# One bank for the first network's product from the second half tile on, and the second attention step in ten groups

**Trace summary.** One profiled execution on the slowest core, in us unless ns is written; L12 is line 12 of the kernel. 1 busy time (PEld: TensorE's weight loads), 2 busy tenths in 40 slices (PEclk: granted clock), 3 DMA queues, 4 the chain that ended last, 5 costly groups with the idle time before them and its releaser, 6 DMA issues.

```text
span 1031.8 us, 25002 instructions
## 1 busy us (share of the span) xinstructions
PE 1015.1 (98%) x11016; PEld 847.7 (82%) x11016; DVE 571.8 (55%) x1096; ACT 484.4 (47%) x849; POOL 10.0 (1%) x19
## 2 busy tenths in 40 slices
PE   9999999999999999999999999999999999999998
PEld 5598887887888788788888888888888888888887
DVE  6878859878787778743476354334334333333222
ACT  7754646656656665755766442232232232232122
POOL 1000000000000000000000000000000000000000
PEclk9999999999999999999999999999999999999999
DMA  9204015013212401301503120100000000000000
GB/s 348 77 11 177 3 51 180 11 34 116 91 33 72 136 17 49 93 2 34 184 31 92 62 91 15 47 1 31 31 1 31 31 1 1 31 1 1 31 1 31
DMA packets 30828, 58.85 MB, mean 57 GB/s; under 512 B 2368, under 2 KB 20672, under 8 KB 29312
## 3 DMA queue, kind: packets, MB, share of 16 engines
q1 hardware_dynamic: 30304, 56.47, 16.4%
q10 hardware_dynamic: 416, 0.79, 0.2%
HBM read 43.88 MB, written 13.37 MB: 55 GB/s over the span
## 4 chain that ended last, share of the span: by engine, by line
PE 58%; issue 0%; ACT 0%
PE bank L845 22%; PE acc L884 11%; PE hps L845 7%; PE acc L1560 7%; PE hps L1542 6%; PE hps L884 4%; PE bank L1410 0%; PE bank L1458 0%; PE bank L1484 0%; PE bank L1439 0%; PE bank L1466 0%; PE bank L1418 0%; PE hps L822 0%; PE hps L823 0%; PE acc L865 0%; PE bank L1501 0%
## 5 line engine op out<-in xcount | busy, mean ns | idle before, releaser
L753 ACT ACTIVATE g<-bank 128x512 f32<-128x512 f32 x72 | 43.2, 600 | 243.1 <-PE bank L845 129.7
L1542 PE MATMUL hps<-xh,w1h 128*128 128x512 f32 (+1 forms) x336 | 127.2, 379 | 4.9 <-ACT h_now L1124 2.4
L1560 PE MATMUL acc<-g1h,w2h 128*128 128x512 f32 (+1 forms) x336 | 124.9, 372 | 0.5 <-issue 0.5
L1542 PE MATMUL hps<-xl,w1h 128*128 128x512 f32 (+1 forms) x336 | 121.9, 363 | 0.0
L1560 PE MATMUL acc<-g1l,w2h 128*128 128x512 f32 (+1 forms) x336 | 121.8, 362 | 0.0
L1560 PE MATMUL acc<-g1h,w2l 128*128 128x512 f32 (+1 forms) x336 | 121.7, 362 | 0.0
L1542 PE MATMUL hps<-xh,w1l 128*128 128x512 f32 (+1 forms) x336 | 121.6, 362 | 0.0
L1142 ACT ACTIVATE g1h<-g 128x512 fp32r<-128x512 f32 (+1 forms) x112 | 64.0, 571 | 110.3 <-DVE g L1340 105.6
L1348 DVE TENSOR_TENSOR g1l<-g,g1h 128x512 fp32r<-128x512 f32 (+1 forms) x112 | 68.6, 613 | 48.1 <-ACT g1h L1142 47.7
L798 DVE TENSOR_TENSOR pr<-g,hps 128x512 f32<-128x512 f32 x36 | 24.8, 688 | 109.8 <-ACT g L753 109.8
L798 DVE TENSOR_TENSOR pr<-g,bank 128x512 f32<-128x512 f32 x36 | 24.7, 687 | 104.8 <-ACT g L753 104.8
(11 more groups left out here) (259 smaller groups left out, 2133.8 us busy)
## 6 DMA issues: line engine op xcount, KB each, us to landing
kqT<-kq SPq DMA_DIRECT2D x11, 1024.0 KB, 6.9
v_in<-v SPq DMA_DIRECT2D x6, 768.0 KB, 4.7
k_in<-k SPq DMA_DIRECT2D x6, 768.0 KB, 5.4
x2d<-x2s SPq DMA_DIRECT2D x18, 256.0 KB, 5.6
x2t<-x2d SPq DMA_DIRECT2D x6, 768.0 KB, 4.5
y<-y_t SPq DMA_DIRECT2D x22, 192.0 KB, 1.9
x2d<-prob SPq DMA_DIRECT2D x20, 192.0 KB, 2.6
v_in<-x2d SPq DMA_DIRECT2D x10, 384.0 KB, 3.3
```

What stands on the lines that cost most here:

```text
L753: act.activation(silu[:, f % 2, :], gps[f % 2][:, :], ACT.Silu).then_inc(e_silu, 1)
L1542: last = pe.matmul(bank_of_h(n, f)[:, 0:WIDTH[n]], wt[:, kk, P * f:P * f + P], xx[:, kk, COLS[n]], start=(kk == 0 and e == 0), stop=(kk == ...
L1560: last = pe.matmul(acc[j][:, 0:WIDTH[n]], wt[:, f, P * j:P * j + P], gg[:, f % 2, 0:WIDTH[n]], start=(f == 0 and e == 0), stop=(f == NF1 - ...
```

**Old kernel.**

| what | before |
|---|---|
| median of 3 runs | 1032.55 us (1032.52 to 1033.91) |
| profiled execution: its own time | 1033.63 us |
| profiled execution: span | 1031.8 us |
| TensorE busy | 1015.1 us (98%) |
| VectorE busy | 571.8 us (55%) |
| ScalarE busy | 484.4 us (47%) |
| granted TensorE clock, mean | 0.999 |

**Reference program.**

```python
k_n = k / (np.linalg.norm(k, axis=-1, keepdims=True) + 1e-06)
for t in range(S):
    kt, vt, bt = (k_n[:, :, t], v[:, :, t], beta[:, :, t, None])
    y[:, :, t] = np.einsum('bhd,bhde->bhe', q[:, :, t], state)
    v_old = np.einsum('bhde,bhd->bhe', state, kt)
    state = state + bt[:, :, :, None] * np.einsum('bhd,bhe->bhde', kt, vt - v_old)
...
h = x @ w_in
g = np.where(h >= 1, h, np.where(h <= -1, 0.0, (h + 1) ** 2 / 4))
x = g @ w_out
...
rms = np.sqrt(np.mean(x * x, axis=-1, keepdims=True) + 1e-06)
xn = x / rms * rms_g
gate = xn @ w_gate
out = (gate / (1 + np.exp(-gate)) * (xn @ w_val)) @ w_out2
```

**Modification.** The one bank for the product begins with block 15, the last of the first half tile, in place of block 31; the attention's fourth bank comes with the unit `GQ` of the second step in place of the third step. The second step's units are put down as the later steps' are: in nine groups of one to three units from the end of the inverse to place 171 of 192, and the two `GQ` together at place 100; before, each of them had a place of its own, up to place 163. The inverse of the third step begins after the group with its `GK` (place 134, before 140), and its steps follow each other at `w / 800` of the two tiles in place of `w / 480`. In every plan the last `g` of a tile now stands right behind its `h`.

```diff
--- before.py
+++ after.py
@@ -81,20 +81,6 @@
     return out + ([] if c else [(("vn", c, n), 9) for n in range(HALVES)])
 
 
-def solve(c):
-
-    out = [(kind, c, hf) for kind in ("up", "Z", "X") for hf in range(HALVES)]
-    if 0 < c < NSTEP - 1:
-        out += [("GK", c + 1, hf) for hf in range(HALVES)]
-    return out
-
-
-def serial(c):
-
-    last = ("KU", NSTEP - 1, HALVES - 1)
-    return [(kind, c, hf) for hf in range(HALVES) for kind in ("KS", "U", "QS", "PU", "KU") if (kind, c, hf) != last]
-
-
 NPIECE = NCHUNK * PIECES
 BESIDE = 20
 
@@ -149,7 +135,7 @@
             (18, ("U", 0, 1)), (21, ("QS", 0, 1)), (26, ("PU", 0, 1)), (30, ("KU", 0, 1))] +         [(38 + n, ("XT", 1, n)) for n in range(KD)] + [(40, ("XE", 1, n)) for n in range(KD)]
 
 
-SINGLE = 2 * NF1 - 1
+SINGLE = NF1 - 1
 LAST_BREAK = 81
 
 
@@ -159,13 +145,15 @@
     (ks0, u0, qs0, pu0, ku0), (ks1, u1, qs1, pu1, ku1) = halves
     out = [[("Z", c, 0), ("Z", c, 1)], [("X", c, 0), ("X", c, 1), ("vn", c, 0)], [("GK", c + 1, 0), ("GQ", c, 0)],
            [ks0, ("GK", c + 1, 1), ("vn", c, 1)], [u0, qs0], [ku0, pu0], [ks1, ("GQ", c, 1)], [u1, qs1], [pu1, ku1]]
+    if c == 1:
+        out[2], out[3], out[6] = [("GK", c + 1, hf) for hf in range(HALVES)], [ks0, ("vn", c, 1)], [ks1]
     last = [("GK", NSTEP, hf) for hf in range(HALVES)] + [("KU", NSTEP - 1, HALVES - 1)]
     return [[u for u in us if u not in last] for us in out]
 
 
 LEAD = 530
 DENSE = 480
-LAST = 0.91
+BESIDE_FIRST = 800
 
 
 def next_body(k, left):
@@ -178,32 +166,19 @@
     if k == 1:
         ev += [((done + n) / total, u) for n, u in second_half()]
         at = (done + 11.5) / total
-    turned = None
     for e, w in left:
         ev.append((at, e))
-        at += w / (DENSE if k > 1 else 1.3 * LEAD if at * total < 36 else LEAD if turned is None else 2.5 * LEAD)
-        if e == ("xd", k, 1):
-            turned = at
-    lead, last = turned, LAST - 0.02
-    us = solve(k) + serial(k) if k == 1 else []
+        at += w / (DENSE if k > 1 else 1.3 * LEAD if at * total < 36 else LEAD)
+    ev += [(at, ("up", k, hf)) for hf in range(HALVES)]
     if k == 1:
-        ev += [((done + 68 + 10 * hf) / total, ("GQ", k, hf)) for hf in range(HALVES)]
-    else:
-        ev += [(at, ("up", k, hf)) for hf in range(HALVES)]
-        groups = breaks(k)
-        begun = max(at * total + 1.5, 15)
-        for n, group in enumerate(groups):
-            place = round(begun + (LAST_BREAK - begun) * n / (len(groups) - 1))
-            ev += [(place / total, u) for u in group]
-            if ("GK", k + 1, HALVES - 1) in group:
-                begin_at = (place + 1) / total
-    begin = None if k == 1 or k + 1 == NSTEP else max(at, begin_at)
-    for n, u in enumerate(us):
-        ev.append((lead + (last - lead) * n / len(us), u))
-        if us[n - 1][0] == "X":
-            ev.append((lead + (last - lead) * (n + 0.5) / len(us), ("vn", k, us[n - 1][2])))
-        if u == ("GK", k + 1, HALVES - 1):
-            begin = max(at, lead + (last - lead) * (n + 1) / len(us))
+        ev += [(100 / total, ("GQ", k, hf)) for hf in range(HALVES)]
+    begun, last = (at * total + 1.5, NFF + 75) if k == 1 else (max(at * total + 1.5, 15), LAST_BREAK)
+    groups, begin = breaks(k), None
+    for n, group in enumerate(groups):
+        place = round(begun + (last - begun) * n / (len(groups) - 1))
+        ev += [(place / total, u) for u in group]
+        if ("GK", k + 1, HALVES - 1) in group:
+            begin = max(at, (place + 1) / total)
     rest = []
     if k + 1 < NSTEP:
         at = begin
@@ -212,7 +187,7 @@
                 ev.append((at, e))
             else:
                 rest.append((e, w))
-            at += w / DENSE
+            at += w / (BESIDE_FIRST if k == 1 else DENSE)
     ev.sort(key=lambda x: x[0])
     out = []
     for e in [e for n in tiles for e in ffn(n)]:
@@ -221,8 +196,9 @@
                 out.append(ev.pop(0)[1])
             done += 1
         if e == ("h", k, NF1 - 1):
-            out += [("XE", k + 1, n) for n in range(KD)]
-        out.append(e)
+            out += [("XE", k + 1, n) for n in range(KD)] + [e, ("g", k, NF1 - 1)]
+        elif e != ("g", k, NF1 - 1):
+            out.append(e)
     return out + [e for _, e in ev], rest
 
 
@@ -252,9 +228,9 @@
 
 
     out, held, at, count = {}, [None] * NPSUM, 0, NBANK
-    for k, u in [(k, u) for k, plan in enumerate(PLANS) for u in plan]:
-        if k == 2 and count == NBANK:
-            count, at, held[NBANK] = NBANK + 1, 0, (("h", 1, NF1 - 2), 0)
+    for u in [u for plan in PLANS for u in plan]:
+        if u == ("GQ", 1, 0):
+            count, at, held[NBANK] = NBANK + 1, 0, (("h", 0, NF1 - 2), 0)
         if u[0] in ("piece", "first"):
             held[NBANK + 2 + (u[2] if u[2] < NPIECE - 2 else 1 - u[2]) % KD] = (u, 0)
             continue
```

**Forecast.** TensorE was taken to set the end of the second half tile, though idle 4.7 of 45 us there. Gains of 3.5 + 0.7 us less a 2 us loss gave 2.2 us less, 1030.3 us, range 1027.6 to 1033.4.

**After the run.** Run time stayed within half a per cent, up by 0.31%.

The changed kernel is slower: 1035.84 us, the median of 22 runs (1034.42 to 1040.52), against 1032.75 us for the kernel before (22 runs, 1031.35 to 1035.26). The ratio is 1.0031, with a 95% interval of 1.0022 to 1.0040.

A forecast was written before the change was run, and what follows sets the result against it.

The forecast's parts named there:

- the third step's inverse, made denser: Half tile: the denser inverse of the next step makes VectorE later at the loop's uncovered products; no separate size given.
- the waits between the attention units: Second half tile: most short TensorE waits of successive attention units go, about 3.5 us of 4.7 us idle.
- fewer switches between large and small products: Second half tile, TensorE: a little gained from fewer such switches, 0.5 to 1 us, 0.7 in the total.
- Spreading: Units spread over the whole half tile, leaving some six network units for a unit's evictions; part of the 3.5 us.
- the loop through the single bank: Half tile's start and after its last attention group: copy chain exceeds TensorE's pace for some eight products, about 2 us lost.
- the sum: Whole kernel: 3.5 + 0.7 us gained, 2 us lost, so 2.2 us less, 1030.3 us.
- The slower outcome that the prediction named: Half tile: ScalarE and VectorE pace all sixteen products, 0.4 us over each, 1034.5 us; chance of slower 0.15.
- the tiles behind are already full on TensorE, so what moves out of them gives back little: Tiles after the half tile: work moved out of them gains little, as TensorE is full; no size given.

**Why the prediction was wrong.**

The prediction said 1030.3 us, with an even chance of a gain over 0.2%; the change made the kernel slower, 1035.84 against 1032.75 us. The main cause is VectorE's list, in two places of the change: the last minimum of each tile, moved, which was priced nowhere, and the third step's inverse, made denser, which was named without a price. The minimum is VectorE's instruction between ScalarE's square and its rounding of a block. In the traces the first made four tile ends longer by 2.1 us in sum, and the second made the same ends longer by 2.1 us and the half tile by 2.3 to 2.5 us. With both undone (the last minimum of each tile in its old place, and the third step's inverse at `w / 480` in place of `w / 800`) the kernel took 1028.63 us, 0.42% less than the kernel before beside it at 1033.25 us. With the minimum alone undone it took 1032.28 us and with the pace alone 1031.58 us. So what is left of the change, the single bank and the ten groups above all, is a gain of 4.6 us (2.9 to 5.7), and by the medians the moved minimum (3.0 to 3.8 us) and the denser inverse (3.7 to 4.5 us) each spent most of it.

- That the waits between the attention units go was right; 3.5 us were forecast for it, and 0.7 us for fewer switches between large and small products. In the kernel with both undone, the half tile, from the rounding of its input to that of the next tile's, takes 75.51 us against 80.93, so 5.4 us are gained. TensorE is idle in it for 3.34 us against 6.50, though 0.7 us of the 3.34 are new waits for the copy: the other waits fell by 3.9 us. Its busy time fell too, from 74.43 to 72.17 us with almost the same number of recorded products (1585 against 1582), whose ends are modelled. These 2.3 us are more than the 0.7 forecast; no run shows whether the switches are their cause. Nor was the gain split between the fourth bank and the grouping. Spreading can have had little part in it: counted alike in the 192 places of the two half tiles, the units from the first `Z` to the last `KU` stand from 126 to 171, and stood from 130 to 168 before (the 163 given with the change is counted from some six places later).
- That the loop through the single bank (copy, relu, square, minimum, rounding) costs 2 us was the wrong reason. With both undone TensorE waits only 0.7 us for the copy in the half tile. What costs there is the denser inverse: from 75.51 to 77.98 us with the minimum in its old place, from 75.77 to 78.05 us with it moved. With the full change the half tile came out 2.9 us shorter, where the sum had 2.2. That it came so near is luck: a gain larger than forecast met a loss of about the forecast size from another cause. One of the waits of the denser inverse, VectorE and TensorE after the change in order of time:

```profile
124.94 1.06 DVE L1170 STREAM_TRANSPOSE sysm<-gram 128x512 f32<-128x512 f32 x1
...
126.03 1.02 DVE L1294 TENSOR_TENSOR v_in<-v_in,bank 128x384 f32<-128x384 f32 x2
...
127.26 0.22 PE L1434 MATMUL bank<-v_in,tt 64*64 64x48 f32 x1 [1.46 <-issue]
```

  The transpose of the next inverse, placed ahead of the group, holds up the subtraction for the attention's values; it ends at 127.05 and TensorE's product starts at 127.26 after 1.46 us idle. The record puts this down to "issue", but the subtraction that it needs had ended only 0.2 us before. With both undone the transpose stands behind the subtraction, and this wait is 0.46 us. The slower outcome that the prediction named, ScalarE and VectorE pacing every product of the half tile to 1034.5 us, is not what happened either, as the half tile got shorter.
- The step that failed is "the tiles behind are already full on TensorE, so what moves out of them gives back little". It looked only at gains. An engine that is full has also something to lose: each tile end with an inverse beside it has a place where VectorE is late already, and TensorE waits there for its first minimum. Before the change TensorE waited there for 0.3 to 0.7 us, after it for 1.7 to 1.9 us. Measured from the rounding of the next tile's input to the copying out of the tile, the four ends lost 1.21, 1.39, 1.07 and 0.64 us, 4.3 us in sum, and the sixth tile, without an inverse, lost nothing. With both undone the four ends are again within 0.05 us of before in sum. The gain of the half tile was there, as forecast; these 4.3 us were the term that the sum had at nothing.
- The moved minimum was in the diff and in no term of the sum. VectorE takes its list in order. Put right behind its product, the minimum makes VectorE wait for ScalarE's square in time that it had filled with inverse rows, and the rows then delay the next tile's first minimum. Moved alone on the kernel before it made 1034.74 us against 1032.36, and at the end of the fifth tile TensorE's wait went from 0.74 to 1.67 us. The Trainium skill says so of the engine: "TensorE: Matmul & The Clock Gate", in its section "Architectural detail: the array is 16× 32×32, not 1× 128×128", calls the queues of ScalarE and VectorE strict first in, first out. The trace agrees: VectorE stood 0.42 us before the minimum, with the rows behind it that it had run at that point before the change.
- The denser pace acts beyond its tile because the rest of each inverse goes over to the next tile, and the following inverse starts from there. So a constant of the half tile put all four transposes of the fifth step's inverse, 4.3 us in all, ahead of the next tile's first minimum at the end of the fourth tile, where with the old pace two of them stand behind it; that end takes 12.29 us with the new pace and 11.32 us with the old one, the minimum being in its old place in both.

What stays open: by these stretches of the traces the minimum is worth 2.1 us, by the medians 3.0 to 3.8 us in the changed kernel, and 2.4 us on the kernel before. The clock does not account for the rest: among executions with a mean granted clock of 1.0 the medians with the minimum moved and with it back are 1034.73 (7 runs) and 1031.29 us (9 runs), 3.4 us apart. The traced execution with the minimum back took 1032.45 us, 1.2 us above that median, so its trace does not hold the whole difference.

**What to carry to other kernels.**

Where several engines walk one common list, price a diff by every engine that takes the moved entry in order: ask what ran in the gap that the entry now leaves or makes, and who waits behind it. A stage where the limiting engine is full is no safe place to move other work to; look in it for the one point where a side engine is already late, and for long instructions that are about to slide there. When a change has a part that acts in one stage and a part that acts in all, mark the stages in the trace and take the difference of each, since a gain in one and losses in four look in the total like a change that did little.

**What was not expected of the hardware.**

TensorE's granted clock fell after idle times of 1.93 and 1.38 us, and once with none over 0.65 us. With the pace alone back (windows of 4 us; TensorE, weight loads, VectorE, ScalarE, GpSimd busy, then the granted clock, the DMA share and GB/s):

```profile
240.00:244.00 4.00, 4.00 (x19) 3.18 (x18) 3.76 (x11) 2.47 (x4) 0.00 (x0) 1.00 0.93 342
244.00:248.00 4.00, 2.07 (x10) 1.42 (x9) 3.64 (x11) 1.23 (x3) 0.00 (x0) 1.00 0.27 113
248.00:252.00 4.00, 4.00 (x12) 3.12 (x13) 3.76 (x12) 3.89 (x8) 0.00 (x0) 0.60 0.01 2
```

TensorE was idle 1.93 us from 245.9 to 247.9, and then the mean clock of 248 to 252 us is 0.60; from 250 to 252 us it is 0.50, the lower of the two levels (1.2 of 2.4 GHz). With both undone, where TensorE stood idle 1.38 us inside a unit of the attention:

```profile
341.00:345.00 4.00, 2.62 (x133) 1.99 (x131) 1.54 (x3) 3.79 (x9) 0.00 (x0) 0.99 0.07 25
345.00:349.00 4.00, 4.00 (x13) 3.17 (x13) 2.92 (x5) 2.01 (x5) 0.00 (x0) 0.58 0.01 4
349.00:353.00 4.00, 4.00 (x19) 3.04 (x17) 0.88 (x2) 2.38 (x4) 0.00 (x0) 1.00 0.55 160
```

The stretch behind it has 0.58. The body of that tile took 77.21 us there and 74.46 us in the run with the minimum alone back, whose clock stayed at 1.00 in this tile. Of these 2.75 us, 1.0 is the longer idle time (1.38 against 0.37 us) and 1.7 is TensorE's busy time (75.83 against 74.09 us), so the fall costs some 1.7 us. It does not come each time: the profiled execution of the full change has four waits of 1.7 to 1.9 us and a mean clock of 1.0. Nor does it need such a wait: with the minimum moved alone the clock is 0.86 from 112 to 116 us and 0.50 from 116 to 120 us, in the half tile, where the longest wait just before was 0.65 us. But 15 of the 22 runs of the full change show a mean clock of 0.998 or less, against 4 of 29 of the kernel before. Among the runs at 1.0 alone the medians are 1034.73 us (7 runs) and 1032.28 us (18 runs), 2.4 us apart, so most of the loss is there without a fall of the clock. So waits may cost more than their own length in some runs; that the clock falls because of those at the tile ends was not tested apart.
